# Attention scores as depth-64 products on two row halves, and value pieces of a pair of heads grouped in four steps of nine

**Profiler page.** One profiled execution on the slowest core, in us unless ns is written; L12 is line 12 of the kernel. 1 busy time (PEld: TensorE's weight loads), 2 busy tenths in 40 slices (PEclk: granted clock), 3 DMA queues, 4 the chain that ended last, 5 costly groups with the idle time before them and its releaser, 6 DMA issues.

```text
span 1211.3 us, 20521 instructions
## 1 busy us (share of the span) xinstructions
PE 1167.8 (96%) x6960; PEld 1006.9 (83%) x6960; DVE 462.6 (38%) x1002; ACT 497.4 (41%) x951; POOL 468.0 (39%) x544
## 2 busy tenths in 40 slices
PE   6999999999899799999999999999959999999998
PEld 4677677676798598989899998989859999898997
DVE  7787777777357421212121212112123131231211
ACT  4677677676550233423333333333342122221211
POOL 4766767664220354546455554545441000000000
PEclk9999999999999799999999999999979999999999
DMA  5342433421424533333324242424230201112000
GB/s 184 99 137 91 140 130 122 140 84 49 135 69 155 185 143 135 113 115 119 124 101 145 89 139 87 139 95 130 95 121 1 79 9 69 36 42 78 9 18 26
DMA packets 57235, 120.37 MB, mean 99 GB/s; under 512 B 10033, under 2 KB 18225, under 8 KB 57201
## 3 DMA queue, kind: packets, MB, share of 16 engines
q1 hardware_dynamic: 50400, 97.64, 23.6%
q0 software_dynamic: 6800, 22.29, 5.6%
HBM read 97.89 MB, written 22.02 MB: 99 GB/s over the span
## 4 chain that ended last, share of the span: by engine, by line
PE 64%; DMA 1%; DVE 1%; ACT 0%; issue 0%; SPq 0%; POOLq 0%; DVEq 0%; ACTq 0%
PE ps L1178 19%; PE ps L1190 18%; PE ps L1226 17%; PE ps L1240 8%; PE ps L1158 2%; PE ps L1201 1%; DMA k_w_raw<-y_scratch 0%; DVE e_w_lo L1356 0%; DMA y_scratch<-e_y_sb,e_dest 0%; SPq L1075 0%; DVE e_xT_lo L1350 0%; ACT e_w_hi L1254 0%; DVE k_w_raw L1377 0%; ACT k_w_raw L1299 0%; DVE e_xT_lo L1383 0%
## 5 line engine op out<-in xcount | busy, mean ns | idle before, releaser
L1109 POOL TENSOR_TENSOR e_w_lo<-k_w_raw,e_w_hi 128x512 fp32r<-128x512 f32 (+1 forms) x97 | 160.6, 1672 | 75.9 <-ACT e_w_hi L1254 75.0
L1178 PE MATMUL ps<-e_xT_hi,e_w_hi 128*128 128x320 f32 x512 | 159.0, 311 | 0.2 <-issue 0.2
L1178 PE MATMUL ps<-e_xT_hi,e_w_lo 128*128 128x320 f32 x512 | 158.8, 310 | 0.0
L1178 PE MATMUL ps<-e_xT_lo,e_w_hi 128*128 128x320 f32 x512 | 158.8, 310 | 0.0
L1365 DVE SCALAR_TENSOR_TENSOR e_hT_lo<-ps,e_hT_hi 128x320 fp32r<-128x320 f32 x128 | 63.0, 492 | 199.0 <-ACT e_hT_hi L1275 199.0
L502 DVE TENSOR_REDUCE neg_max<-ps 128x1 f32<-128x576 f32 x144 | 109.0, 757 | 63.7 <-PE ps L328 59.3
L1226 PE MATMUL ps<-e_xT_hi,e_w_hi 128*128 128x384 f32 x384 | 129.4, 337 | 1.6 <-DVE e_xT_lo L1383 1.6
L1226 PE MATMUL ps<-e_xT_lo,e_w_hi 128*128 128x384 f32 x384 | 129.2, 337 | 0.0
L1226 PE MATMUL ps<-e_xT_hi,e_w_lo 128*128 128x384 f32 x384 | 129.1, 336 | 0.0
L1190 PE MATMUL ps<-e_w_hi,e_hT_hi 128*128 128x512 f32 x320 | 128.3, 401 | 0.0
L1190 PE MATMUL ps<-e_w_hi,e_hT_lo 128*128 128x512 f32 x320 | 125.1, 391 | 0.0
(11 more groups left out here) (203 smaller groups left out, 2329.0 us busy)
## 6 DMA issues: line engine op xcount, KB each, us to landing
k_w_raw<-in_moe_w SPq DMA_DIRECT2D x18, 2048.0 KB, 8.4
a_q_raw<-in_q SPq DMA_DIRECT2D x15, 640.0 KB, 4.1
a_k_raw<-in_k SPq DMA_DIRECT2D x15, 576.0 KB, 5.0
k_w_raw<-y_scratch SPq DMA_DIRECT2D x10, 768.0 KB, 5.4
v_sb<-in_v SPq DMA_DIRECT2D x16, 352.0 KB, 2.9
k_raw<-x_scratch SPq DMA_DIRECT2D x18, 256.0 KB, 2.7
out<-e_x_rows SPq DMA_DIRECT2D x18, 256.0 KB, 2.0
x_scratch<-e_x_rows SPq DMA_DIRECT2D x16, 256.0 KB, 2.3
```

The lines of the kernel that those rows point to most:

```text
L1109: nc.gpsimd.tensor_tensor(lo[:, c, :], raw[:, c, :], as_f32(hi[:, c, :]), ALU.subtract).then_inc(lo_sem, 1)
L1178: last = nc.tensor.matmul(ps[:, 2 * (f % 2) + half, 0:HALF], w[:, c, f * P:(f + 1) * P], x[:, c, cols], start=(c == 0 and r == 0), stop=(c ...
```

**Old kernel.**

| what | value |
|---|---|
| time, median of 3 | 1214.0 us |
| the profiled execution's own time | 1213.03 us |
| its span | 1211.3 us |
| TensorE busy | 1167.8 us, 96% |
| TensorE weight loads busy | 1006.9 us, 83% |
| ScalarE busy | 497.4 us, 41% |
| GpSimd busy | 468.0 us, 39% |
| VectorE busy | 462.6 us, 38% |

**Reference program.**

```python
scores = scale * np.matmul(q, k.transpose(0, 1, 3, 2))
thresh = np.max(scores, axis=-1, keepdims=True) - tau
scores = np.where(scores >= thresh, scores, -1000000000.0)
attn = np.exp(scores - np.max(scores, axis=-1, keepdims=True))
attn = attn / (np.sum(attn, axis=-1, keepdims=True) + 1e-09)
x = np.matmul(attn, v)      # then _moe_ref(x, ...) and _moe2_ref(x, ...)
```

**Change tried.** The scores become products of depth 64. The left 288 keys are kept in the upper 64 rows and the right 288 in the lower 64, q is held as a high and a low part in both halves, and each half of the array computes one bank of the slot: three terms (q high k high, q high k low, q low k high) times two halves are six products in place of four. The tail tile has twelve. K of the second head is held twice, rolled and not rolled (KB = 3 blocks of 288 columns where there were two of 576). The value pieces go from seven steps to four, and the copy of the first output half moves from step 2 to step 1.

```diff
-                for half in range(2):
-                    a, b = half * KH, (half + 1) * KH
-                    if t < PACK:
-                        cols = slice(t // 2 * P, t // 2 * P + P)
-                        for r, kT in enumerate((k_hi, k_lo)):
-                            last = nc.tensor.matmul(slot(t)[:, half, :], q_st[par][:, t % 2, cols],
-                                                    kT[par][:, t % 2, a:b], start=(r == 0), stop=(r == 1))
...
+                if t < PACK:
+                    heads, cols = ((t % 2, t % 2),), slice(t // 2 * P, t // 2 * P + P)
+                else:
+                    heads, cols = ((0, 0), (1, 2)), slice(FULL * P, QW)
+                terms = [(h, kb, q, k) for h, kb in heads for q, k in ((q_hi, k_hi), (q_hi, k_lo), (q_lo, k_hi))]
+                for n, (h, kb, q, k) in enumerate(terms):
+                    for half in range(2):
+                        rows = slice(half * HD, (half + 1) * HD)
+                        last = nc.tensor.matmul(slot(t)[:, half, :], q[par][rows, h, cols], k[par][rows, kb, :],
+                                                start=(n == 0), stop=(n == len(terms) - 1))
                 last.then_inc(scores_done, 1)
...
-            OWN = {7: ((0, 0),), 8: ((0, 1),)}
-            LATE = {0: ((0, 2),), 1: ((0, 3), (0, 4)), 2: ((1, 0),), 3: ((1, 1), (1, 2)), 4: ((1, 3), (1, 4))}
+            OWN = {7: ((0, 0), (0, 1))}
+            LATE = {0: ((0, 2), (0, 3), (0, 4)), 2: ((1, 0), (1, 1)), 4: ((1, 2), (1, 3), (1, 4))}
...
-                    if before and t in (2, 5):
-                        o_copy(g - 1, t // 3, first and par == 1)
+                    if before and t in (1, 5):
+                        o_copy(g - 1, t // 5, first and par == 1)
...
-                    nc.gpsimd.tensor_scalar(q_st[par][:, h, :], q, low_rows[:], 1.0, ALU.mult, ALU.mult).then_inc(prep_step, 1)
+                    nc.gpsimd.tensor_copy(q_hi[par][:, h, :], q).then_inc(prep_step, 1)
...
-                    st = q_st[par][:, h, :]
-                    nc.gpsimd.tensor_tensor(st, q, as_f32(st), ALU.subtract).then_inc(prep_step, 1)
+                    nc.gpsimd.tensor_tensor(q_lo[par][:, h, :], q, as_f32(q_hi[par][:, h, :]), ALU.subtract)\
+                        .then_inc(prep_step, 1)
...
-    k2 = np.empty((NPAIR, 2, HD, 2, SEQ), k.dtype)
-    k2[:, :, :, 0] = kT[:, None, :, 0]
-    k2[:, :, :, 1] = np.roll(kT[:, None, :, 1], TAIL, axis=-1)
+    k2 = np.empty((NPAIR, 2, HD, KB, KH), k.dtype)
+    for n, keys in enumerate((kT[:, :, 0], np.roll(kT[:, :, 1], TAIL, axis=-1), kT[:, :, 1])):
+        for half in range(2):
+            k2[:, half, :, n] = keys[:, :, half * KH:(half + 1) * KH]
```

More of the change, by code:

```diff
@@ L30 @@
 VB = 2 * FULL + 3
+KB = 3
 NPAIR = NH // 2
@@ L100, in attention @@
         q_raw = [m.sb(f"a_q_raw{i}", [P, 2, QW]) for i in range(2)]
-        k_raw = [m.sb(f"a_k_raw{i}", [P, 2, SEQ]) for i in range(2)]
+        k_raw = [m.sb(f"a_k_raw{i}", [P, KB, KH]) for i in range(2)]
         v_sb = [m.sb(f"v_sb{i}", [P, VB, HD]) for i in range(2)]
-        q_st = [m.sb(f"q_st{i}", [P, 2, QW], F32R) for i in range(2)]
-        k_hi = [m.sb(f"k_hi{i}", [P, 2, SEQ], F32R) for i in range(2)]
-        k_lo = [m.sb(f"k_lo{i}", [P, 2, SEQ], F32R) for i in range(2)]
+        q_hi = [m.sb(f"q_hi{i}", [P, 2, QW], F32R) for i in range(2)]
+        q_lo = [m.sb(f"q_lo{i}", [P, 2, QW], F32R) for i in range(2)]
+        k_hi = [m.sb(f"k_hi{i}", [P, KB, KH], F32R) for i in range(2)]
+        k_lo = [m.sb(f"k_lo{i}", [P, KB, KH], F32R) for i in range(2)]
         expo = [m.sb(f"expo{i}", [P, SEQ]) for i in range(2)]
@@ L117, in attention @@
         tau_ok = m.sb("tau_ok", [P, 1])
-        low_rows = m.sb("low_rows", [P, 1])
         x_main = [keep.x_rows[:, i, :] for i in range(2)]
@@ L214, in _ @@
                 sp.dma_start(q_raw[0][:, h, :], q2[0, :, h, :]).then_inc(first_loaded[h], 16)
-                sp.dma_start(k_raw[0][:, h, :], k2[0, :, h, :]).then_inc(first_loaded[h], 16)
+                kb = slice(0, 1) if h == 0 else slice(1, KB)
+                sp.dma_start(k_raw[0][:, kb, :], k2[0, :, kb, :]).then_inc(first_loaded[h], 16)
             load_qk(1, 1)
@@ L265, in split @@
                 done = 10 * (g - 1) + n
-                q, k = q_raw[par][:, h, :], k_raw[par][:, h, :]
+                q = q_raw[par][:, h, :]
+                kb = slice(0, 1) if h == 0 else slice(1, KB)
                 if part == 0:
@@ L270, in split @@
                     wait_alone(pool, prep_step, done, passed)
-                    nc.gpsimd.tensor_scalar(q_st[par][:, h, :], q, low_rows[:], 1.0, ALU.mult, ALU.mult).then_inc(prep_step, 1)
+                    nc.gpsimd.tensor_copy(q_hi[par][:, h, :], q).then_inc(prep_step, 1)
                 elif part == 2:
                     wait_alone(pool, prep_step, done, passed)
-                    st = q_st[par][:, h, :]
-                    nc.gpsimd.tensor_tensor(st, q, as_f32(st), ALU.subtract).then_inc(prep_step, 1)
+                    nc.gpsimd.tensor_tensor(q_lo[par][:, h, :], q, as_f32(q_hi[par][:, h, :]), ALU.subtract)\
+                        .then_inc(prep_step, 1)
                 elif part == 3:
-                    nc.gpsimd.tensor_copy(k_hi[par][:, h, :], k).then_inc(prep_step, 1)
+                    nc.gpsimd.tensor_copy(k_hi[par][:, kb, :], k_raw[par][:, kb, :]).then_inc(prep_step, 1)
                 else:
                     wait_alone(pool, prep_step, done, passed)
-                    nc.gpsimd.tensor_tensor(k_lo[par][:, h, :], k, as_f32(k_hi[par][:, h, :]), ALU.subtract)\
-                        .then_inc(prep_step, 1)
+                    nc.gpsimd.tensor_tensor(k_lo[par][:, kb, :], k_raw[par][:, kb, :], as_f32(k_hi[par][:, kb, :]),
+                                            ALU.subtract).then_inc(prep_step, 1)
             SPLITS = ((0, 1), (2,), (3, 4), (5, 6), (7,), (8,), (9,), (), ())
@@ L554, in pair @@
                     mask(g, par, t, first)
-            nc.vector.memset(low_rows[0:HD], 0.0)
-            nc.vector.memset(low_rows[HD:P], 1.0)
             dve.wait_ge(tau_loaded, 16)
@@ L562, in _ @@
             for h in range(2):
-                q, k = q_raw[0][:, h, :], k_raw[0][:, h, :]
+                q = q_raw[0][:, h, :]
+                kb = slice(0, 1) if h == 0 else slice(1, KB)
                 dve.wait_ge(first_loaded[h], 32)
                 nc.vector.tensor_scalar(q, q, tau_ok[:], HD ** -0.5, ALU.mult, ALU.mult).then_inc(first_step, 1)
-                nc.vector.tensor_copy(k_hi[0][:, h, :], k).then_inc(first_step, 1)
+                nc.vector.tensor_copy(k_hi[0][:, kb, :], k_raw[0][:, kb, :]).then_inc(first_step, 1)
                 dve.wait_ge(first_step, 5 * h + 1)
-                nc.vector.tensor_scalar(q_st[0][:, h, :], q, low_rows[:], None, ALU.mult).then_inc(first_step, 1)
+                nc.vector.tensor_copy(q_hi[0][:, h, :], q).then_inc(first_step, 1)
                 dve.wait_ge(first_step, 5 * h + 3)
-                nc.vector.tensor_tensor(k_lo[0][:, h, :], k, as_f32(k_hi[0][:, h, :]), ALU.subtract).then_inc(first_step, 1)
-                st = q_st[0][:, h, :]
-                nc.vector.tensor_tensor(st, q, as_f32(st), ALU.subtract).then_inc(first_step, 1)
+                nc.vector.tensor_tensor(k_lo[0][:, kb, :], k_raw[0][:, kb, :], as_f32(k_hi[0][:, kb, :]), ALU.subtract)\
+                    .then_inc(first_step, 1)
+                nc.vector.tensor_tensor(q_lo[0][:, h, :], q, as_f32(q_hi[0][:, h, :]), ALU.subtract).then_inc(first_step, 1)
             maximum(0, 0)
@@ L1489, in lay_out @@
     out["q"] = q2.reshape(NPAIR, P, 2, QW)
-    out["k"] = k2.reshape(NPAIR, P, 2, SEQ)
+    out["k"] = k2.reshape(NPAIR, P, KB, KH)
     out["v"] = v2
```

**Forecast.** TensorE was taken to bound the attention stage. Per pair, -1.4 + 1.0 - 0.45 + about 0.7 = -0.15 us, times 16 = -2.4 us, and half a microsecond less at the start, gave 1211 us, range 1200 to 1229.

**After the run.** About level: a run takes 0.16% less time than it did.

The kernel after takes 1212.1 us (median of 20 runs, 1210.45 to 1214.36), the one before 1214.3 us (20 runs). The ratio is 0.9984, with a 95% interval of 0.9978 to 0.9990: about 2 us faster, a sixth of a per cent, and the interval leaves out 1.

A forecast was written before the change was run, and what follows sets the result against it.

The forecast's parts named there:

- The row halves run together: Attention scores: six half-depth products take three intervals, saving 0.13 us a tile and 1.4 us a pair with the tail tile.
- Changing shape eats most of that: Score groups: one or two changes each on leaving a divided array, about 0.1 us apiece, cost 0.8 to 1.4 us a pair.
- Three value groups fewer: Value products in attention: three groups fewer save about 3 x 0.15 = 0.45 us a pair.
- Steps without value pieces: Attention steps with transposes and scores only: scores wait for ScalarE some 0.4 us in about three places a pair.
- The sum: Whole kernel: -0.15 us a pair, times 16 = -2.4 us, and half a microsecond less preparation at the start.
- The chances: Whole kernel's time: faster by over 0.3% 0.42, within 0.3% 0.26, slower by over 0.3% 0.32.

**Why the prediction was right.**

The main cause, stated outright: depth-64 scores on both row halves are worth 6.6 us, and gathering the value pieces in four steps of nine takes 4.3 us of it back. With the scores changed alone the kernel took 1207.8 us, against 1214.3 us before and 1212.1 us with both. What takes it back is TensorE's wait for ScalarE: the scores behind a step without value pieces wait for ScalarE's copy of the tail block, which stands behind an exponential. With these copies merely moved ahead of the exponential, in three tiles of nine, the changed kernel took 1206.0 us.

Term by term, in a pair of heads, which took 18.7 us before (a couple is the two products of one term, on the two row halves; an entry is the change from the whole to the divided array, an exit the change back):

- **The row halves run together, and a tile's scores save 0.13 us (forecast 1.4 us a pair, with the shared tail tile).** Right. Couples start 0.13 us apart, as single full-depth products did, and there are three of them where there were four products. Eight tiles give 1.04 us, and the shared tail tile went from 1.27 us (its first product to the output transpose) to 0.99 us: 1.3 us. The Trainium skill, page "TensorE: Matmul & The Clock Gate", section "Why this matters for your kernels", has products in distinct row groups running concurrently; the trace agrees for two halves, by those 0.13 us.
- **Changing shape eats most of that (forecast some 0.1 us a change, 0.8 to 1.4 us a pair, 1.0 in the sum).** Right in size: with the scores changed alone a pair took 18.26 us, 0.44 us less than before, so about 0.9 us of the 1.3 us was lost. The places are less even than forecast, which spoke of leaving a divided array: the entry is the larger part. An entry shows as 0.17 to 0.18 us (0.59 for 0.41 us from the transposes to the scores) in the steps without a tail transpose; in the others the wait for the tail copy hides it. An exit to transposes shows as 0.09 us, an exit to value products as nothing (0.22 us with either kind of scores). So in the steps where nothing hides the entry the new scores are 0.08 us slower, and the gain comes from the others and from the tail tile. That the change of shape is the cause was shown by two runs: two of the four transposes put between the first score products and the rest, which adds one entry and one exit to a step, cost 0.35 us with depth-64 scores (1238.7 us in all), and nothing with full-depth scores (1.03 for 1.04 us, 1216.9 us in all). The Trainium skill, page "TensorEngine Tiling (Array Packing)", Key Properties, says that a change of tiling mode drains TensorE. These runs agree in that a change costs time, and give its price; that it is a drain they do not show by themselves.
- **Three value groups fewer save 0.45 us.** Right: groups of one, two and three pieces took 0.64, 1.12 and 1.60 us, so a piece is 0.48 us and a group 0.16 us besides.
- **Steps without value pieces bring waits for the tail copy, 0.4 us in three places, 0.7 us in the sum.** Right in kind, cause and place, and the sum's 0.7 us, which is not three times 0.4, was the nearer of the two. (Of the five steps without value pieces that the forecast counts, 5 and 6 had none before either; the three new ones are 1, 3 and 8.) The steps behind these three, 2, 4 and 0, show 0.96 us from the tail transpose to the scores against 0.69 us with a value piece in the step ahead: about 0.26 us each, 0.8 us a pair.
- **The sum, -0.15 us a pair and -0.5 us at the start.** A pair took 0.13 us less and the start 0.5 us less. The start is partly luck: in the profiled execution the second head's operands landed early, and in two of the kernels with the same preparation the first output transposes came 0.4 and 1.2 us later than before the change. In the pairs, four terms about right left a remainder that is no larger than the doubt about each of them. A tenth of a microsecond on the wait in each of its three places moves the total by 5 us, so the forecast of 1211 us against 1212.1 us is closer than its terms deserved.
- **The chances.** 0.42 for over 0.3% faster was the largest, though the sum itself came to 0.25%; the measured gain, 0.16%, lies within 0.3%.

What the sum did not see: the terms do not add. Gathering the value pieces costs 8.6 us with the old scores (1222.9 us) and 4.3 us with the new ones. Three times in a pair a step without value pieces is followed by one with a tail block. From the first one's start to the second one's scores the two kinds of scores take the same in two of the three places (2.26 us with either in steps 8 and 0, 2.19 us in steps 1 and 2, means of 13 pairs), because ScalarE's chain is the floor. There the entry of the depth-64 form costs nothing, and what its couples save in the first step of the two is lost as well; only the second step's saving is kept. In the third place, steps 3 and 4, the old scores take 2.35 us and the new ones 2.15 us. That is VectorE held up by GpSimd: a small addition of 0.16 us took 1.0 us, until GpSimd's 1.41 us subtraction for the next pair had ended, and the mask behind it came 0.46 us late. The new kernel has a subtraction of 0.80 us there and no such wait. With the tail copies moved ahead of the exponential as well, the kernel with the old scores waited 0.93 us in this place and took 1218.6 us; in the one late pair in which GpSimd has nothing to prepare, the stretch took 1.99 us and not 2.74 or more. That ScalarE's chain is the floor in the other two places is shown by moving the tail copies, which made steps 8 and 0 0.2 to 0.3 us shorter with either kind of scores.

Left open: the rest of the difference between 8.6 and 4.3 us (each was measured in four runs, with an interval of some 2 us to either side); what moving the held addition would give; and whether a value piece left in step 8, 1 or 3 would beat the change of ScalarE's order.

**What to carry to other kernels.**

Price a divided array by its entries and exits as well as by its concurrency: here 0.13 us saved in a group of scores stands against 0.17 us for the entry and up to 0.09 us for the exit. Three couples alone lost 0.08 us where nothing hid the entry, and won 0.13 us where a wait hid it. When work that fills TensorE is gathered in fewer steps, look at the steps that it leaves: the engine that frees a buffer (here ScalarE, with an exponential ahead of a small copy) may then end last, and moving the small copy forward is worth a trial. When a wait is put down to an engine's last instruction, look at the ones ahead of it for one that is longer than elsewhere: here the wait was for a mask, and what came late was a 128x9 addition ahead of it, held to six times its length. Test the parts of a combined change alone; here one part was worth three times the whole.

**What the runs showed of the hardware.**

- One entry into the row-divided array and one exit from it, with transposes on both sides, cost 0.35 us; interleaving transposes with full-array products cost nothing measurable in the same place (1.03 for 1.04 us).
- A group of column-divided products (the value pieces) costs 0.16 us on top of 0.48 us a piece. From couples on row halves to products on column halves it is 0.22 us (155.55 to 155.77 us in the trace after), no more than from full products to the same value products (0.22 us, 159.40 to 159.62 us before): going from one division to the other costs no more than going into it from the whole array.
- VectorE's addition on 128x9 elements takes 0.16 to 0.17 us. Started while GpSimd is in its subtraction for k low, it ends 0.03 to 0.04 us after that subtraction in 83 of 84 cases, and is up to 1.08 us long (the 84th started 0.07 us before the subtraction's end and was not delayed).
